# A sequence mixing product rebuilt as seven half-size block products

### What is the reference?

```python
def _moe2_ref(x, w_in, g_ln, w_sg, b_sg, w_out) -> np.ndarray:
    h = x @ w_in
    c = np.float32(np.sqrt(2.0 / np.pi))
    h = 0.5 * h * (1.0 + np.tanh(c * (h + 0.044715 * h ** 3)))
    d_ff = h.shape[-1]
    u, v = (h[..., :d_ff // 2], h[..., d_ff // 2:])
    mu = np.mean(v, axis=-1, keepdims=True)
    var = np.mean((v - mu) ** 2, axis=-1, keepdims=True)
    v_n = (v - mu) / np.sqrt(var + 1e-06) * g_ln
    v_s = np.einsum('ts,bsd->btd', w_sg, v_n) + b_sg[None, :, None]
    gated = u * v_s
    return (x + gated @ w_out).astype(np.float32)
```

### What does the change do?

The mixing product is computed as seven block products after Winograd's form of Strassen's scheme: the normalised v of both sequences is a matrix of four blocks (first and second half of a sequence's tokens, by sequence), `w_sg` transposed is one of four blocks of 384 x 384, and sums and differences of blocks (`g_s1` to `g_s4`, `g_t1` to `g_t4`) are multiplied instead of the blocks. Each product has 4 channel blocks x 3 token tiles x 3 matmuls of 384 columns. `w_sg` is loaded in four blocks and `w_out` whole. VectorE adds each finished product, scaled by `g_ln`, from PSUM into one or two of the four output blocks in `acc`; the output is gated and split in five parts (`PARTS`). The value half now runs ahead of the gate half. `g_s1` to `g_s4` and part of the low parts are made on VectorE while the gate half runs; the `g_t` sums and the other low parts are on GpSimd, save `g_t1` and three low parts, which are on VectorE. High parts are copied by ScalarE, some of them into the memory of `x2h` and of operands that an earlier product has used.

The functions `tensor`, `vector`, `scalar`, `gpsimd` and `sync` of the program change so (memory offsets, semaphore names and the host's slicing of the weights are left out):

```diff
@@ -58,7 +58,7 @@
...
-GATED = (2, 3, 4)
+GATED = (3, 5, 5)
@@ -79,10 +79,22 @@
...
+SG_BANKS = (BANKS_A, BANKS_B, BANKS_A, BANKS_A, BANKS_B, BANKS_B, BANKS_A)
+SG_TAKEN = (0, 2, 1, 3, 4, 5, 6)
+SG_LAST = (None, None, 0, 2, 1, 4, 3)
...
+PARTS = ((0, 0, 0, CH), (3, 1, 0, CH), (1, 3, 0, P), (1, 3, P, CH), (2, 2, 0, CH))
@@ -475,11 +538,13 @@
...
-            with sp.Fori(0, NCH) as c:
-                for j in range(2):
-                    load_w(w_sg, c * 2 + j, c * 2 + (J_SG + j), j, 576)
-            for n in range(JOBS_OUT):
-                load_w(w_out, n, J_OUT + n, n % 2, DM)
+            sp.wait_ge(chan_done, NWIDE * KD)
+            load(g_t2[:, :], w_sg, 0, w11_in)
+            load(w22[:, :], w_sg, 3, w22_in)
+            load(g_t3[:, :], w_sg, 1, w12_in)
+            load(g_t4[:, :], w_sg, 2, w21_in)
+            sp.wait_ge(gate_done, NWIDE * KD)
+            load(wow[:, :], w_out, 0, out_in)
@@ -615,28 +678,55 @@
...
-            with pool.Fori(0, NCH) as c:
-                for j in range(2):
-                    lo("sg", c * 2 + j, c * 2 + (J_SG + j), j)
-            for b in range(B):
-                with pool.Fori(0, TPB) as j:
-                    pool.wait_ge(vnh_done, j + (b * TPB + 1))
-                    pool.tensor_tensor(rows(vnl[b], j, DM), rows(vraw[b], j, DM),
-                                       rows(vnh[b], j, DM).bitcast(F32), ALU.subtract
-                                       ).then_inc(vnl_done, 1)
-            for n in range(JOBS_OUT):
-                lo("out", n, J_OUT + n, n % 2)
-            for c in range(NCH):
-                pool.wait_ge(gh_done, c + 1)
-                pool.tensor_tensor(half_chunk(gl, c), by_k(gated[c % 2][:, :]), half_chunk(gh, c).bitcast(F32),
...
+            gate_w_lo(g_wl[0], g_t2, g_wh[0], 1)
+            pool.wait_ge(w22_in, 16)
+            pool.wait_ge(w12_in, 16)
+            make_gate_t(g_t3, w22, g_t3, ALU.subtract)
+            gate_w_lo(g_wl[1], g_t4, g_wh[1], 2)
+            pool.wait_ge(g_w_lo, 2)
+            pool.wait_ge(g_t_made, 1)
+            make_gate_t(g_t2, g_t3, g_t2, ALU.add)
+            pool.wait_ge(g_t_made, 2)
+            make_gate_t(g_t4, g_t4, g_t2, ALU.subtract)
+            pool.wait_ge(g_t_made, 3)
+            gate_w_lo(g_t3l, g_t3, g_wh[1], 6)
+            gate_w_lo(g_t4l, g_t4, g_wl[1], 7)
...
+            late_z_lo(g_s4l, g_s4, 0, 6)
...
+            gated_lo(0)
+            late_z_lo(z22l, z22, 1, 7)
+            pool.wait_ge(out_hi, 1)
+            pool.tensor_tensor(wol[:, :], wow[:, :], woh[:, :].bitcast(F32), ALU.subtract).then_inc(out_lo, 1)
+            for n in range(1, len(PARTS)):
+                gated_lo(n)
@@ -801,40 +891,77 @@
...
+            for t in range(NT):
+                if t == TPB:
+                    act.wait_ge(w_lo, J_SG)
+                act.wait_ge(val_done, t + 1)
+                act.activation(rows(vraw[t // TPB], t % TPB, DM), bank_a(t % 4), ACT.Gelu_apprx_tanh
+                               ).then_inc(val_used, 1)
+                if t == 8:
+                    act.wait_ge(w11_in, 16)
+                    gate_w(g_wh[0], g_t2)
+                if t == 10:
+                    act.wait_ge(w21_in, 16)
+                    gate_w(g_wh[1], g_t4)
+            act.wait_ge(moments_done, NT)
+            act.activation(rstd[:, 0:NT], moments[:, :].rearrange("p (t two) -> p t two", two=2)[:, :, 1],
+                           ACT.Sqrt, bias=consts[:, 1:2]).then_inc(std_done, 1)
             for c in range(NWIDE):
...
-                    act.activation(wide_tile(gate, k, c), bank_a(k)[:, 0:WIDE],
+                    act.activation(wide_tile(gate, k, c), bank_b(k)[:, 0:WIDE],
                                    ACT.Gelu_apprx_tanh).then_inc(gate_used, 1)
-            for b in range(B):
-                for j in range(TPB):
-                    t = b * TPB + j
-                    act.wait_ge(val_done, t + 1)
-                    act.activation(rows(vraw[b], j, DM), bank_b(t % 4), ACT.Gelu_apprx_tanh
...
-            for c in range(NCH):
-                act.wait_ge(gated_done, c + 1)
-                act.activation(half_chunk(gh, c), by_k(gated[c % 2][:, :]), ACT.Copy).then_inc(gh_done, 1)
+                    if (c, k) == (0, 1):
+                        act.wait_ge(norm_done, SG_K)
+                        gate_z(z11h, g_s1)
+                    if (c, k) == (0, 2):
+                        act.wait_ge(norm_done, 2 * SG_K)
+                        gate_z(z12h, g_s4)
+                    if (c, k) == (1, 1):
+                        act.wait_ge(g_s_made, 2)
+                        gate_strip(0, g_s2[:, :])
+                    if (c, k) == (2, 0):
+                        act.wait_ge(g_s_made, 4)
+                        gate_strip(1, g_s3)
+            act.wait_ge(gate_done, NWIDE * KD)
+            act.wait_ge(g_t_made, 2)
+            gate_w(g_t2h, g_t2)
+            gate_strip(2, g_s1)
+            act.wait_ge(sg_done, KD)
+            act.wait_ge(g_t1_made, 1)
+            gate_w(g_wh[0], g_t1)
+            gate_w(g_wl[0], w22)
+            act.wait_ge(sg_done, 2 * KD)
+            gate_w(g_wh[1], g_t3)
+            act.wait_ge(g_t_made, 3)
+            gate_w(g_wl[1], g_t4)
+            act.wait_ge(sg_done, 3 * KD)
+            gate_strip(0, g_s4)
+            gated_hi(0)
+            act.wait_ge(out_in, 16)
+            act.activation(woh[:, :], wow[:, :], ACT.Copy).then_inc(out_hi, 1)
+            act.wait_ge(sg_done, 4 * KD)
+            gate_strip(1, z22)
+            for n in range(1, len(PARTS)):
+                gated_hi(n)
@@ -1080,33 +1203,114 @@
...
-                dve.wait_ge(std_done, b + 1)
-                dve.reciprocal(rstd[:, NT + b * TPB:NT + (b + 1) * TPB], rstd[:, b * TPB:(b + 1) * TPB]
-                               ).then_inc(rstd_done, 1)
-                dve.wait_ge(rstd_done, b + 1)
-                dve.wait_ge(moments_done, (b + 1) * TPB)
-                for j in range(TPB):
-                    t = b * TPB + j
-                    dve.tensor_scalar(rows(vraw[b], j, DM), rows(vraw[b], j, DM),
-                                      moments[:, 2 * t:2 * t + 1], rstd[:, NT + t:NT + t + 1],
-                                      ALU.subtract, ALU.mult).then_inc(norm_done, 1)
-
+            dve.wait_ge(std_done, 1)
+            dve.reciprocal(rstd[:, NT:2 * NT], rstd[:, 0:NT]).then_inc(rstd_done, 1)
+            dve.wait_ge(rstd_done, 1)
+            dve.wait_ge(moments_done, NT)
+            for t in range(NT):
+                value = rows(vraw[t // TPB], t % TPB, DM)
+                dve.tensor_scalar(value, value, moments[:, 2 * t:2 * t + 1], rstd[:, NT + t:NT + t + 1],
+                                  ALU.subtract, ALU.mult).then_inc(norm_done, 1)
+
...
+            def sums(first, end, step, n):
+
+                return acc[:, :].rearrange("p (s k t) -> p s k t", s=NCH, k=KD)[:, first:end:step, n, :]
+
+            def add_gated(p, n, out, into, count):
+
+                return dve.scalar_tensor_tensor(
+                    out=out, in0=ps[:, SG_BANKS[p][n], 0:CH].unsqueeze(1).broadcast_to([P, count, CH]),
+                    scalar=gln[:, n:n + 1], in1=into, op0=ALU.mult, op1=ALU.add)
+
...
+            gate_z_lo(z11l, g_s1, z11h, 1)
+            dve.wait_ge(norm_done, NT)
+            make_gate_s(g_s3, g_s1, g_s3, ALU.subtract)
+            dve.wait_ge(g_s_made, 1)
+            make_gate_s(g_s2[:, :], z22, g_s3, ALU.subtract)
+            gate_z_lo(z12l, g_s4, z12h, 2)
+            dve.wait_ge(g_s_made, 2)
+            dve.wait_ge(g_z_lo, 2)
+            make_gate_s(g_s1, g_s2[:, :], g_s1, ALU.add)
+            make_gate_s(g_s4, g_s4, g_s2[:, :], ALU.subtract)
...
+            dve.wait_ge(g_s_made, 4)
+            strip_lo(g_s2l, g_s2[:, :], 0, 3)
+            strip_lo(g_s3l, g_s3, 1, 4)
...
-            for c in range(NCH):
-                h = c % 2
-                if c >= 2:
-                    dve.wait_ge(gl_done, c - 1)
-                for k in range(KD):
-                    dve.wait_ge(sg_done, c * KD + k + 1)
-                    dve.scalar_tensor_tensor(out=gated[c % 2][:, k * CH:(k + 1) * CH],
-                                             in0=bank_a(k)[:, 0:CH], scalar=gln[:, k:k + 1],
-                                             in1=bsg[:, h * CH:(h + 1) * CH], op0=ALU.mult,
-                                             op1=ALU.add).then_inc(sg_used, 1)
-                    if c == 0:
-                        hi("out", k, J_OUT + k, k % 2, (J_OUT + k) // 2)
-                dve.wait_ge(sg_used, (c + 1) * KD)
-                dve.tensor_tensor(by_k(gated[c % 2][:, :]), by_k(gated[c % 2][:, :]), half_chunk(gate, c), ALU.mult
-                                  ).then_inc(gated_done, 1)
+            dve.wait_ge(w22_in, 16)
+            dve.wait_ge(g_t_made, 3)
+            dve.wait_ge(gate_done, NWIDE * KD)
+            dve.tensor_tensor(g_t1[:, :], w22[:, :], g_t2[:, :], ALU.subtract).then_inc(g_t1_made, 1)
```

(246 more changed lines are left out.)

37 lines of the change are left out of this document (16 added, 21 removed).

### What did one profiled run look like?

How to read it: one execution, slowest core, us unless ns; L and a number is a source line. 1 busy time by engine, 2 the same in 40 slices (tenths; PEclk the granted TensorE clock), 3 DMA queues, 4 the chain that set the end, 5 groups by cost and what they waited for, 6 DMA issues and landing times.

```text
span 371.4 us, 6442 instructions
## 1 busy us (share of the span) xinstructions
PE 350.9 (94%) x2532; PEld 310.3 (84%) x2532; DVE 220.6 (59%) x460; ACT 165.1 (44%) x277; POOL 177.5 (48%) x114
## 2 busy tenths in 40 slices
PE   5678779999999999999999999999999999999996
PEld 2556667878899999999988888888888999998885
DVE  3889977899779999997522220201265944324222
ACT  1789997899954315461253324122175302011000
POOL 2476734898858000532549968530053875233000
PEclk9899999999999999999999999999999999999999
DMA  7999967000000000300201321330000020001222
GB/s 270 414 401 406 364 229 302 0 1 2 1 2 0 2 0 0 115 0 8 93 0 58 88 88 39 101 110 2 0 0 2 0 58 0 0 0 58 85 104 94
DMA packets 11691, 32.45 MB, mean 87 GB/s; under 512 B 1424, under 2 KB 2704, under 8 KB 11024
## 3 DMA queue, kind: packets, MB, share of 16 engines
q1 hardware_dynamic: 11664, 32.07, 24.0%
HBM read 28.92 MB, written 3.15 MB: 86 GB/s over the span
## 4 chain that ended last, share of the span: by engine, by line
PE 63%; DVE 18%; ACT 9%; issue 5%; DMA 4%; SPq 0%; POOL 0%; DVEq 0%; ACTq 0%
PE ps L1125 51%; PE ps L1266 4%; PE ps L1267 3%; PE ps L1268 3%; DVE probs L875 2%; DMA kt<-k_t 2%; DVE resid L1002 2%; DVE y L991 2%; ACT probs L651 2%; DVE zr L986 1%; DMA vt<-v_t 1%; DVE vsum L866 1%; DVE zl L991 1%; ACT zi L708 1%; ACT ps L712 1%
## 5 line engine op out<-in xcount | busy, mean ns | idle before, releaser
L651 ACT ACTIVATE probs<-probs,negmax 128x120 f32<-128x120 f32 x96 | 30.4, 383 | 9.9 <-DVE negmax L875 9.9
L631 POOL TENSOR_TENSOR vnl<-vraw,vnh x12 | 16.9, 1443 | 34.3 <-ACT vnh L822 34.3
L1125 PE MATMUL ps<-wsh,vnl 128*128 128x384 f32 (+1 forms) x96 | 32.1, 334 | 0.0
L1125 PE MATMUL ps<-wsh,vnh 128*128 128x384 f32 (+1 forms) x96 | 32.1, 334 | 0.0
L1125 PE MATMUL ps<-wsl,vnh 128*128 128x384 f32 (+1 forms) x96 | 32.1, 334 | 0.0
L1002 DVE TENSOR_TENSOR resid<-resid,ps 128x384 f32<-128x384 f32 (+3 forms) x28 | 25.2, 943 | 6.7 <-PE ps L1268 6.7
L1266 PE MATMUL ps<-w1h,x 128*128 128x384 f32 x72 | 24.1, 335 | 0.6 <-issue 0.6
L1266 PE MATMUL ps<-w0h,zh 128*128 128x384 f32 x72 | 24.2, 337 | 0.4 <-DVE t1l L1008 0.4
L638 POOL TENSOR_TENSOR gl<-gated,gh 128x1536 fp32r<-128x1536 f32 x4 | 14.0, 3498 | 22.2 <-ACT gh L826 22.2
L826 ACT ACTIVATE gh<-gated 128x1536 fp32r<-128x1536 f32 x4 | 6.0, 1491 | 40.0 <-DVE gated L1108 40.0
L1078 DVE BATCH_NORM_STATS2 stats<-vraw 128x6 f32<-128x512 f32 x12 | 8.3, 689 | 25.5 <-ACT vraw L813 25.5
(11 more groups left out here) (155 smaller groups left out, 1108.3 us busy)
## 6 DMA issues: line engine op xcount, KB each, us to landing
vs<-v_win SPq DMA_DIRECT2D x8, 780.0 KB, 8.9
kt<-k_t SPq DMA_DIRECT2D x8, 400.0 KB, 7.6
qs<-q_t SPq DMA_DIRECT2D x8, 384.0 KB, 6.4
vt<-v_t SPq DMA_DIRECT2D x8, 384.0 KB, 6.9
out<-resid SPq DMA_DIRECT2D x12, 256.0 KB, 2.0
t<-w_tokr SPq DMA_DIRECT2D x2, 1152.0 KB, 7.7
raw<-w_sg SPq DMA_DIRECT2D x8, 288.0 KB, 2.9
raw_in<-w_in SPq DMA_DIRECT2D x8, 256.0 KB, 2.7
```

The source lines that it names most:

```text
L631: pool.tensor_tensor(rows(vnl[b], j, DM), rows(vraw[b], j, DM), rows(vnh[b], j, DM).bitcast(F32), ALU.subtract).then_inc(vnl_done, 1)
L651: last = act.activation(p, p, ACT.Exp, bias=negmax[s][:, j:j + 1], scale=-1.0)
L1125: last = pe.matmul(dst, a, b, start=n == 0, stop=n == len(every) - 1)
```

### How fast was the old version?

| | before |
|---|---|
| time, median of 3 | 373.31 us (373.03 to 373.4) |
| profiled execution | 373.2 us, span 371.4 us |
| TensorE (PE) busy | 350.9 us, 94% of the span, 2532 matmuls |
| VectorE (DVE) busy | 220.6 us, 59% |
| ScalarE (ACT) busy | 165.1 us, 44% |
| GpSimd (POOL) busy | 177.5 us, 48% |
| granted TensorE clock, mean | 0.995 of full speed |
| chain that ended last, by engine | PE 63%, DVE 18%, ACT 9%, issue 5%, DMA 4% |

### What was predicted before the run?

TensorE was taken to bound the whole last layer, with an unbroken matmul chain of 153.36 us. The sum was 373.3 - 6.3 (dropped matmuls) + 0.5 (GpSimd wait) = 367.5 us, range 366.6 to 370.0.

### Did it help?

Change in run time: -0.61%.

The changed kernel takes 371.5 us at the median of 18 runs (370.08 to 374.17), the kernel before 373.69 us in 18 runs of the same measurement (373.03 to 375.74): a ratio of 0.9939, 95% interval 0.9926 to 0.9951, so 2.2 us or 0.6% faster. The profiled execution took 370.88 us, with a span of 368.9 us.

A forecast was written before the change was run, and what follows sets the result against it.

The forecast's parts named there:

- 36 dropped matmuls of 384 columns: Mixing product: 36 of 288 matmuls go, at 0.175 us each, 6.3 us, all on TensorE's path.
- The sums and splits of the value blocks fit into the gate half: Gate half, 32.4 us: VectorE's eight sums or splits take 14 us, plus some 15 for statistics and normalising.
- VectorE keeps up with its adds: Mixing: VectorE's adds come to 3 to 5 us per product, under the product's 6.3 us.
- GpSimd ends its part 43.8 us into the mixing: Mixing: GpSimd's 14.8 us of splits, begun at about 29, end near 43.8, without slack before the output product at 44.1.
- the term of 0.5 us: Before the output product: 0.5 us taken as lost because GpSimd's splits have no slack.
- The start at 29: Mixing: GpSimd can begin its splits at about 29 us in, once ScalarE has copied its strip.
- 6.6 us for the w_out split: GpSimd in the mixing: splitting w_out takes four times 1.65 us, 6.6 of its 14.8 us.
- its route to "slower": VectorE and GpSimd hold each other up, several products' operands come 2 us late, TensorE stands over 7 us: about 375 us; chance 0.04.
- Behind the last product the remaining work is hidden under the first output chunk: After the seventh product: add, gating, high part and split take about 8 us with handovers, inside the chunk's 10.8 us.
- The rest of the kernel keeps its time: Outside the mixing product: the other three stages of the last layer keep their matmuls; the sum adds no time elsewhere.

The follow-up runs named there:

- a short w_out split: Changed kernel with GpSimd splitting only 128 of 2048 w_out columns, the rest copied on ScalarE without the subtraction: 368.24 us, ratio 0.9865 to the kernel before.
- the late multiply: Changed kernel with the fourth part's gating multiply moved behind the seventh product's adds on VectorE, nothing left out: 369.59 us, ratio 0.9894 to the kernel before.

### Why was the prediction too optimistic?

The forecast was 367.5 us (366.6 to 370.0), made of 373.3 minus 6.3 us of dropped matmuls plus 0.5 us of waiting. Measured: 371.5, which is 4.0 us more. The wait of TensorE makes up 2.4 us of that (2.9 us against 0.5), the kernel before, slower in this measurement (373.69 against 373.3), 0.4, the products 0.15, and about 1.1 us lie outside the last layer.

**TensorE bounds the last layer, and 36 dropped matmuls of 384 columns are worth 0.175 us each.** Right. The seven products take 43.79 us where the 288 matmuls took 49.94: 6.15 us, against 6.3 forecast.

**The sums and splits of the value blocks fit into the gate half, and VectorE keeps up with its adds.** Right. The eight sums and splits took 1.76 us each and the normalising 9.6 us, the first product followed the gate half at once, and no matmul of the seven products waits: 43.79 us is 252 x 0.1738 us, and the old pitch was 49.94 / 288 = 0.1734.

**GpSimd ends its part 43.8 us into the mixing, just ahead of the output product at 44.1, and 0.5 us is lost.** This is the step that failed: GpSimd's chain ended 46.6 us into the mixing (332.67 - 286.11), and the term of 0.5 us measured 2.9. The chain (z22, w_out, then 2048 columns of gated output) was to begin 29 us in and to take 14.8 us. In the changed kernel it began 30.8 us in (316.93 - 286.11) and took 15.7 us. With the gating multiplies replaced by a one-input instruction of the same length, 1754 ns, it began 29.1 us in (316.63 - 287.53), its w_out split took 4.61 us in place of 6.14, the wait of TensorE was gone, and the kernel took 368.4 us against 371.9.

So this is the main cause of the shortfall: VectorE's gating multiply (two SBUF inputs) and GpSimd's splits exclude each other for whole instructions. The multiply of the first part takes 3.47 us in place of 1.75 and so starts GpSimd's chain 1.7 us late; later multiplies stretch the w_out split by 1.5 us and the two splits of gated output together from 4.8 to 6.1. The first output chunk waits 2.91 us for the last link.

The start at 29 was right for a chain that nothing holds up. Its length was right by luck: undisturbed it takes 12.8 us, ends near 41.9 and leaves 1.9 us of slack, not 0.3. The forecast charged 6.6 us for the w_out split, four times a mean of 1.65 us, and that mean already held one such hold-up: in the kernel before three of the four pieces took 1.28 to 1.30 us and one 2.75, held up by a gating multiply. So the sum had a hold-up in it without knowing, and left out the others: the late start and the stretched splits of the gated output. It had named the mutual hold-up only as its route to "slower", priced at over 7 us, and put none of it into the sum.

**Behind the last product the remaining work is hidden under the first output chunk of 10.8 us.** True, but by less than was thought: it was forecast as 8 us and lasted 11.9 (329.9 to 341.8). That is more than the first chunk's 10.8 us; the second chunk did not wait, as TensorE itself had started 2.9 us late. With the one-input instruction it was 7.7 us.

**The rest of the kernel keeps its time.** At the median this missed by about 1.1 us: 6.15 - 2.91 = 3.24 us were due and 2.2 were measured. From the first matmul of the channel product to the end of the span the traces show 183.9 us before and 180.8 and 180.7 us after, so the last part gives the 3.2 us that are due, and what is missing lies ahead of it. Single executions scatter there: the first angle matmul, at the end of the attention stage, starts at 58.71 us in the trace of before and at 59.41 and 58.35 us in the two traces of the changed kernel, and the channel product starts 128.7 us after it in all three. Both traces are of executions faster than the changed kernel's median, so none shows the missing 1.1 us itself. Runs grouped by their mean granted clock hint at where it is: at 0.995 the kernel before has a median of 373.4 us (7 of 15 runs) and the changed one 370.4 us (7 of 18 runs of another measurement; 370.2 in 2 runs of the same one), near the 3.24 due; at 0.991 the changed one takes 371.8 (7 of 18), while the kernel before takes 373.9 there (2 runs). Why the changed kernel loses more there, with no source line of the attention stage changed, was not tested and stays open.

### What carries over to other kernels?

When a change moves elementwise work onto VectorE beside a busy GpSimd, look first at which VectorE instructions have both inputs in SBUF: each can wait for GpSimd's current instruction (here up to about 3.3 us, an estimate: 1024 columns took 4.51 us, and alone two thirds of the 1.75 us of 1536), and GpSimd for it. Add those waits to the chain that TensorE waits for before trusting durations measured with the other engine idle. Look too at the shortest and the longest instruction behind a mean: a mean of 1.65 us here stood for three pieces of about 1.3 us and one of 2.75 that had stood still. If GpSimd's queue has more slack than the hold-ups take, they cost little (0.25 us with a short w_out split); where it has less, a cheap remedy is order: issue a two-input instruction that nobody needs yet after the one whose result is awaited, which alone gave back 1.0 of 2.9 us here. And a trace of both engines' timelines tells a lock from shared bandwidth: the late instruction ends one full duration after the other's end.

### What did the runs show of the hardware?

- A two-input multiply of 1536 columns takes 1.75 us alone and 3.47 us when it meets a GpSimd split under way; a reduce of the same columns, with one SBUF input, takes 1.75 us in the same place beside a running split, and 20 adds with one input in PSUM and one in SBUF take 605 ns on average beside such splits, 613 in the kernel before. The Trainium skill, "SBUF — State Buffer", section "Who interferes with whom", says that a VectorE instruction with at most one SBUF input, outside the 2-port modes, does not contend with GpSimd; this agrees with the 1754 ns.
- The delay is carried back and forth: the split of w_out started at 320.40 us, just as the held-up multiply got its turn at 320.44, and took 6.14 us instead of 4.61, which is 1.53 us more, nearly the multiply's own 1.75.
- The granted clock is not steady in the attention stage: in the first trace of the changed kernel it reads 0.57 for the stretch from 24 to 28 us, after 4 us in which TensorE was busy for 1.96; with the one-input instruction it reads 0.50 there, the lower of the two levels 1.2 and 2.4 GHz, after 4 us with 1.13 busy. In the trace of before it reads 0.64 from 12 to 16 us, and with the late multiply 0.65 from 56 to 60, though these kernels run the same instructions there. Behind the attention stage no trace shows a mean below 1.00.
